# Correction pass of the attention-value product with a 64-column stationary operand, in a fused attention, MLP and expert kernel

**Trace summary.** The page is one execution under the profiler, slowest core; times in us unless marked ns, Lnnn a source line. Parts: engine busy times, 40 slices in busy tenths (PEclk is TensorE's granted clock), DMA queues, the critical chain, the costliest instruction groups (busy, mean ns, idle before and its releaser), DMA issues.

```text
span 1125.1 us, 18063 instructions
## 1 busy us (share of the span) xinstructions
PE 1081.4 (96%) x5820; PEld 938.6 (83%) x5821; DVE 686.9 (61%) x1607; ACT 545.3 (48%) x1303; POOL 277.5 (25%) x448
## 2 busy tenths in 40 slices
PE   5799999999999999999999999999999999999995
PEld 4689899899989889989989989887787787777883
DVE  4688867776777776787776754654645223752221
ACT  4576664555564655465556433433634223542221
POOL 3433232423232333242333220104212001301000
PEclk9899999999999999999999999999999999999997
DMA  8335212221222121222131104316655111811110
GB/s 261 119 121 177 69 48 65 81 64 44 69 76 65 53 93 44 74 71 64 44 102 43 49 33 176 120 48 237 251 191 192 47 37 52 315 35 47 37 35 22
DMA packets 44489, 106.03 MB, mean 94 GB/s; under 512 B 10302, under 2 KB 17342, under 8 KB 44416
## 3 DMA queue, kind: packets, MB, share of 16 engines
q1 hardware_dynamic: 29760, 54.47, 16.2%
q0 software_dynamic: 11632, 39.62, 9.6%
q10 hardware_dynamic: 3024, 11.01, 2.9%
HBM read 89.85 MB, written 16.29 MB: 94 GB/s over the span
## 4 chain that ended last, share of the span: by engine, by line
PE 80%; DVE 9%; ACT 4%; issue 4%; DMA 1%; POOL 0%; SPq 0%; DVEq 0%; ACTq 0%; POOLq 0%
PE triple L783 21%; PE triple L797 20%; PE triple L996 13%; PE triple L973 12%; PE triple L754 3%; PE double L708 3%; PE double L812 2%; PE triple L743 1%; PE double L983 1%; PE triple L951 1%; PE triple L983 1%; DVE r L1405 1%; PE double L805 1%; ACT wset L1168 1%; DVE xsum L1396 1%
## 5 line engine op out<-in xcount | busy, mean ns | idle before, releaser
L783 PE MATMUL triple<-xthi,wset 128*128 128x384 f32 x1024 | 290.2, 343 | 0.7 <-DVE xtlo L1400 0.5
L797 PE MATMUL triple<-wset,h2hi 128*128 128x512 f32 x768 | 247.7, 403 | 1.5 <-DVE h2lo L1407 1.5
L783 PEld LDWEIGHTS triple<-xthi,wset 128*128 128x128 f32 x1024 | 189.1, 189 | 5.9 <-DVE xtlo L1400 3.1
L996 PE MATMUL triple<-wset,eht 128*128 128x512 f32 x672 | 175.2, 403 | 1.0 <-DVE eht L1531 1.0
L783 PE MATMUL triple<-xtlo,wset 128*128 128x384 f32 x512 | 173.6, 339 | 0.0
L973 PE MATMUL triple<-wset,ext 128*128 128x512 f32 x672 | 167.1, 397 | 0.0
L797 PEld LDWEIGHTS triple<-wset,h2hi 128*128 128x128 f32 x768 | 136.7, 189 | 24.7 <-DVE h2lo L1407 2.0
L797 PE MATMUL triple<-wset,h2lo 128*128 128x512 f32 x384 | 151.6, 395 | 0.0
L1124 ACT ACTIVATE r<-triple 128x384 f32<-128x384 f32 x128 | 62.4, 487 | 183.0 <-PE triple L783 182.7
L973 PEld LDWEIGHTS triple<-wset,ext 128*128 128x128 f32 x672 | 124.2, 188 | 26.2
L996 PEld LDWEIGHTS triple<-wset,eht 128*128 128x128 f32 x672 | 121.8, 189 | 27.5 <-issue 3.6
(11 more groups left out here) (192 smaller groups left out, 1655.8 us busy)
## 6 DMA issues: line engine op xcount, KB each, us to landing
raw_qk<-qk SPq DMA_DIRECT2D x64, 454.0 KB, 3.3
stage<-w_exp POOLq DMA_DIRECT2D x48, 512.0 KB, 5.7
xg<-expert_rows SPq DMA_DIRECT2D x29, 257.0 KB, 2.7
raw_v<-v SPq DMA_DIRECT2D x55, 128.0 KB, 2.3
mlp_stage<-w_mlp ACTq DMA_DIRECT2D x13, 512.0 KB, 3.9
stage<-w_exp SPq DMA_DIRECT2D x8, 512.0 KB, 6.5
stage<-w_exp ACTq DMA_DIRECT2D x8, 512.0 KB, 3.8
raw_vs<-vs SPq DMA_DIRECT2D x8, 256.0 KB, 3.2
```

The costliest lines, as they stand in the source:

```text
L783: mm = pe.matmul(up[j % 2][:, 0:BT], w_in[:, a, j // 2, c, P * (j % 2):P * (j % 2) + P], xt[par][b][:, c, :], start=c == 0 and (a, b) == P ...
L797: mm = pe.matmul(acc[q][:, :], h2[a][:, j % 2, P * q:P * q + P], w_out[:, b, j, :], start=j == 0 and (a, b) == PASSES[0], stop=j == NJ - 1 ...
L996: mm = pe.matmul(yps[:, :], eht[a][:, P * c:P * c + P], w2[par][:, b, c, :], start=c == 0 and (a, b) == PASSES[0], stop=c == FC - 1 and (a ...
```

**Old kernel.**

| | before |
|---|---|
| time, median of 3 runs | 1125.71 us |
| lowest and highest | 1125.51 and 1126.05 us |
| the profiled execution, its own time | 1126.6 us |
| its span in the trace | 1125.1 us |
| PE (TensorE) busy | 1081.4 us, 96% |
| PEld (weight loads, overlap PE) busy | 938.6 us, 83% |
| DVE (VectorE) busy | 686.9 us, 61% |
| ACT (ScalarE) busy | 545.3 us, 48% |
| POOL (GpSimd) busy | 277.5 us, 25% |

**Reference program.**

```python
# attention: batch 4, heads 8, seq 768, head_dim 64, window 128, 4 sink positions
scores = scale * np.matmul(q, k.transpose(0, 1, 3, 2))
keep = is_sink | in_window
scores = np.where(keep, scores, -1000000000.0)
a = np.exp(scores - np.max(scores, axis=-1, keepdims=True))
a = a / (np.sum(a, axis=-1, keepdims=True) + 1e-09)
x = np.matmul(a, v)                          # heads joined: 3072 x 512
h = np.maximum(x @ w_in, 0.0)                # 512 -> 2048
x = h * h @ w_out                            # 2048 -> 512
# top-1 of 8 experts, 512 -> 1024 -> 512 each
for e in range(E):
    h = np.maximum(x[mask] @ w1[e], 0.0)
    out[mask] = gate_w[mask, None] * eom[mask, e, None] * (h @ w2[e])
```

**Change tried.** In the pass with the low part of p (`b == 1`), the stationary operand is the high half of v alone, 64 columns in place of 128, and the result goes to rows 0 to 63 of the PSUM bank alone. The product of the low part of p and the low part of v is left out. The pass with the high part of p, the number of matmuls and their moving columns are as before.

```diff
                     for kb in range(1 if first else 0, KB):
                         c0, c1 = max(0, kb - 1) * P, min(QB, kb + 1) * P
                         p0 = P * max(0, 2 * kb - 1)
-                        mm = pe.matmul(dst[:, c0:c1], vhl[:, kb, :, :].rearrange("p a d -> p (a d)"),
+                        rows = P if b == 0 else D
+                        mm = pe.matmul(dst[0:rows, c0:c1], vhl[:, kb, 0:rows // D, :].rearrange("p a d -> p (a d)"),
                                        pt[b][:, :, :, :].rearrange("p q s c -> p (q s c)")[:, p0:p0 + c1 - c0],
                                        start=b == 0 and kb == (1 if first else 0), stop=b == 1 and kb == KB - 1,
                                        skip_group_check=True)
```

**Predicted.** The prediction took TensorE to bound the stretch from 60 to 660 us, busy 592 of 600 us. It summed 1126 + 8 (shape changes) - 1 (shorter loads) = 1133 us, with a range of 1124 to 1147 us.

**Effect.**

| | before | after |
|---|---|---|
| time, median of 10 runs | 1125.53 us | 1122.11 us |
| lowest and highest | 1123.53 and 1126.05 us | 1121.44 and 1123.64 us |
| the profiled execution, its span | 1125.1 us | 1122.2 us |

The account below looks back on a forecast made before the run.

Parts of the forecast that it names:

- TensorE bounds the stretch: From 60 to 660 us TensorE is busy 592 of 600 us, so matmul gains or losses go almost whole into the end.
- the cost of a change of the array's shape: TensorE switching 128 output columns to 64 and back, twice a unit: up to 18 us in 55 units, taken as 8 us.
- the size of the gain: Half-width weight loads in the low pass: at most 0.05 us a pass, 3 us in 55 units; 1 us taken.
- the loads overlap: Reason for expecting nearly nothing from shorter weight loads in the attention-value product: they already overlap; 1 us taken off.
- The stated way to the other side: Shape change costs nothing, shorter loads give their whole 0.05 us a unit: 1123 us; faster by over 0.2% had chance 0.1.

**Why the prediction was wrong.**

The main cause of the 3.4 us: TensorE's weight loads bound the low pass of the attention-value product, and half the stationary columns made them half as long. Cutting that pass to 64 moving columns while keeping 128 stationary columns left it at 415 ns (456 before the cut) and the kernel at 1125.1 us, against 1125.57 us for the kernel before; the same cut with 64 stationary columns took 203 ns and 1117.74 us. There the matmuls with 128 fp32r stationary columns kept 112 ns from start to start, those with 64 kept 58 ns. A 256-column matmul streams for 118 ns and hides a load of 112; a 128-column one streams for 60 and does not. In the change the four distances of the low pass went from 112, 172, 113, 60 ns to 60, 118, 117, 60 ns, which is pure streaming. The 172 stands behind a 256-column matmul, because a record can start before its own load is done: what the 128-column matmul ahead could not cover shows one distance later. With 64 stationary columns in the high pass as well, that pass fell from 411 to 355 ns in the same way. The Trainium skill, TensorE: Matmul & The Clock Gate, LDWEIGHTS (loading the stationary operand), gives a load's time as its columns divided by 1.2, in ns; by that an estimate is 107 and 53 ns. The distances of 112 and 58 ns measured here lie 5 ns above each and keep its proportion to the columns.

Point by point:

- That TensorE bounds the stretch, so that a saving in the matmuls reaches the end, was right in the main. Of 3.9 us taken from the low passes 2.8 us were left from the first to the last unit in the traces, 3.4 us in the medians of ten runs. Three waits of TensorE, on ScalarE's exponentials and on two results of VectorE, grew by 0.6 us.
- The step that failed is the cost of a change of the array's shape, put at 8 us (up to 0.16 us twice in 55 units, from the tail of a matmul that the stream overlaps). It is zero as far as these runs can tell. With the high and the low pass interleaved matmul by matmul, the width changed eight times a unit in place of twice; the eight matmuls took 765 ns against 766, and the kernel 1122.63 us against 1122.11. A matmul's record lasts 0.22 us or more while its successor starts 0.06 us after it, before and after the change alike: that tail went on being overlapped, and nothing in the trace had said that a narrower load makes the engine empty first. The Trainium skill, TensorEngine Tiling (Array Packing), Tiling Modes, says that changing the tiling mode drains the engine; no drain appears here, and whether the 64-column loads changed the mode at all the records don't tell. They name only 64 active columns.
- The second step that failed was the size of the gain, put at 1 us and at most 0.05 us a pass, since "the loads overlap". The low pass itself stood in the rows at 0.46 us against 0.35 us of streaming, an excess of 0.11 us, but 0.05 us, the excess of the high pass, which doesn't change, was used as the bound. With its own excess, 0.1 us in the 31 units of four matmuls and 0.055 us in the 24 of three, 55 units give about 4.4 us and 1121 us, beside the 1122.11 us measured. Excesses of the same size in two places, 112 in place of 60 and 172 in place of 118 ns, were the sign of the loads, and so were the router's matmuls in the kernel before, 112 ns apart with 16 moving columns.
- The stated way to the other side (no cost for the shape, shorter loads worth their whole excess, 1123 us) is what happened. It had a chance of 0.1, and its 1123 us lay outside the stated range, which began at 1124. That it came within 1 us of the measured time is partly luck: it had half of the excess of a unit of four matmuls, and waits took back some of the real one.

What stays open: whether the 64-column loads are another tiling mode at all, and where 0.5 us of the 3.9 us taken from the low passes went.

**What to carry to other kernels.**

In these traces a small matmul costs the longer of its streaming and the load of the next stationary operand. With fp32r operands and moving blocks of 128 columns, count the stationary columns first, and drop those whose product isn't needed. Measure the excess of a pass, its start-to-start distances less moving columns times the streaming time of a column, in the very pass that the change touches. Charge an unseen penalty such as a drain only with a row that shows it, and give the case without it its own chance.

**What the runs showed of the hardware.**

- Successive matmuls with fp32r stationary operands and 64 moving columns (29 ns of streaming) kept 112 ns with 128 stationary columns and 58 ns with 64. The records of the loads, 189 and 134 ns, differ by about the same amount.
- With 128 fp32 stationary columns and 16 moving ones the distance was 112 ns too, but 26 ns for the first pair of a series.
- The start of a matmul's record doesn't tell that its load is done: a matmul that has to wait for its load has a longer record (333 against 274 ns with 256 columns), and the delay stands in the distance behind it.
- Alternating between 128 and 64 stationary columns at each matmul cost nothing measurable: distances of 56 to 61 and 116 to 121 ns, equal to streaming, but for the one of 170 ns behind a 128-column load that had 60 ns to hide in.
- A bf16 stationary operand of 128 columns was much cheaper: in the kernel before, the ranking's matmuls with 8 moving columns start 25 ns apart, and their loads last 96 ns:

```profile
L823 PEld LDWEIGHTS double<-onehot,ones_b 128*128 128x128 bf16 x24 | 1.6, 96 | 0.0
```
